# The opening of a fused attention and two-layer kernel: loads, first attentions, turns and g_hi rearranged

**Profiler page.** One profiled execution on the slowest core, in us unless ns is written; L12 is line 12 of the kernel. 1 busy time (PEld: TensorE's weight loads), 2 busy tenths in 40 slices (PEclk: granted clock), 3 DMA queues, 4 the chain that ended last, 5 costly groups with the idle time before them and its releaser, 6 DMA issues.

```text
span 1190.2 us, 24987 instructions
## 1 busy us (share of the span) xinstructions
PE 1121.5 (94%) x9725; PEld 927.3 (78%) x9725; DVE 731.4 (61%) x824; ACT 620.5 (52%) x648; POOL 71.6 (6%) x52
## 2 busy tenths in 40 slices
PE   1674999999999999999999999999999999999997
PEld 1454888888888888888888888888888888888885
DVE  5872847658474766747476675847567584755432
ACT  1353655464645546464554646464464646556543
POOL 7852100000000000000000000000000000000000
PEclk9786999999999999999999999999999999999999
DMA  6241010010101001010100101010010101000001
GB/s 187 62 109 44 2 48 14 10 43 8 45 13 46 13 12 44 8 43 13 46 13 13 44 7 42 13 46 13 18 41 7 42 12 46 13 13 14 2 6 22
DMA packets 80774, 36.83 MB, mean 31 GB/s; under 512 B 61683, under 2 KB 77427, under 8 KB 80625
## 3 DMA queue, kind: packets, MB, share of 16 engines
q1 hardware_dynamic: 79024, 36.35, 12.0%
q10 hardware_dynamic: 1728, 0.20, 0.1%
HBM read 24.30 MB, written 6.29 MB: 26 GB/s over the span
## 4 chain that ended last, share of the span: by engine, by line
PE 89%; DVE 3%; SPq 2%; POOL 1%; issue 1%; ACT 1%; DMA 1%; DVEq 0%; ACTq 0%; POOLq 0%
PE hidden L757 37%; PE acc L768 19%; PE acc L776 18%; PE acc L772 9%; PE hidden L761 5%; SPq L389 2%; DVE g_lo L593 1%; DVE g_hi L591 1%; POOL first L312 1%; POOL term L284 0%; DVE tail L266 0%; POOL tail L266 0%; PE hidden L849 0%; DMA raw<-term 0%; DVE attn L312 0%
## 5 line engine op out<-in xcount | busy, mean ns | idle before, releaser
L757 PE MATMUL hidden<-xin,win 64*128 64x512 f32 x4064 | 661.4, 388 | 21.4 <-DVE xin L606 21.0
L768 PE MATMUL acc<-g_hi,wout 64*128 64x512 f32 x2032 | 547.8, 389 | 11.3 <-DVE g_hi L591 7.3
L757 PEld LDWEIGHTS hidden<-xin,win 64*128 64x128 f32 x4064 | 477.4, 185 | 100.6 <-ACT first L475 21.4
L593 DVE TENSOR_TENSOR g_lo<-gate,g_hi 128x1024 fp32r<-128x1024 f32 x256 | 319.3, 1247 | 225.6 <-ACT g_hi L486 221.3
L768 PEld LDWEIGHTS acc<-g_hi,wout 64*128 64x128 f32 x2032 | 376.1, 185 | 53.5 <-issue 8.5
L776 PE MATMUL acc<-g_hi,wout 64*128 64x512 f32 x1016 | 313.9, 389 | 0.0
L776 PE MATMUL acc<-g_lo,wout 64*128 64x512 f32 x1016 | 313.9, 389 | 0.0
L772 PE MATMUL acc<-g_lo,wout 64*128 64x512 f32 x1016 | 313.3, 388 | 0.0
L475 ACT ACTIVATE first<-hidden 128x1024 f32<-128x1024 f32 x128 | 131.5, 1027 | 232.3 <-PE hidden L757 227.5
L482 ACT ACTIVATE gate<-hidden 128x1024 f32<-128x1024 f32 x128 | 131.6, 1028 | 215.9 <-PE hidden L757 215.2
L772 PEld LDWEIGHTS acc<-g_lo,wout 64*128 64x128 f32 x1016 | 188.4, 185 | 19.8
(11 more groups left out here) (78 smaller groups left out, 352.7 us busy)
## 6 DMA issues: line engine op xcount, KB each, us to landing
window<-x SPq DMA_DIRECT2D x14, 960.0 KB, 4.9
out<-work SPq DMA_DIRECT2D x372, 16.0 KB, 1.4
raw<-term SPq DMA_DIRECT2D x360, 16.0 KB, 1.8
work<-moe_w_out SPq DMA_DIRECT2D x8, 384.0 KB, 3.3
work<-moe_w_in SPq DMA_DIRECT2D x4, 512.0 KB, 7.1
work<-moe_w_in SPq DMA_DIRECT2D x8, 256.0 KB, 4.2
probs<-weight_gen SPq DMA_DIRECT2D x1, 1568.0 KB, 16.3
window<-x SPq DMA_DIRECT2D x2, 384.0 KB, 13.3
```

Source lines behind the costliest of these rows:

```text
L593: nc.vector.tensor_tensor(g_lo[:, s.k, :], gate[:, s.k, :], g_hi[:, s.k, :], ALU.subtract).then_inc(g_ready, 1)
L757: return nc.tensor.matmul(hidden[:, s.k, chunk, :], w[rows, wi, odd if chunk else even], xt[rows, xi, :], start=start, stop=stop)
L768: return nc.tensor.matmul(acc[b.acc][:, 0, :], wo[rows, 2 * b.j + c, wcols], g_hi[rows, b.k, c * N:(c + 1) * N], start=start, stop=False)
```

**Starting point.**

- median of 3 runs: 1188.94 us
- profiled execution: 1191.96 us, span 1190.2 us
- TensorE busy: 1121.5 us (94% of the span)
- VectorE busy: 731.4 us (61%)
- ScalarE busy: 620.5 us (52%)
- GpSimd busy: 71.6 us (6%), all in the first 125 us
- granted TensorE clock, mean: 0.98 of full

**Reference program.**

```
w = softmax(weight_gen, axis=-1)                 # 8 heads, 7 taps
x = sum over k of w[.., k] * x_pad[s + k]        # 24 columns per head
x = relu(x @ w_in1)**2 @ w_out1                  # 8192 tokens, 192 -> 2048 -> 192
h = x @ w_in2
out = (h * sigmoid(1.702 * h)) @ w_out2
```

**Change tried.**

- **Loads.** SP issues the logits of group 0 only, half of the halos, pieces 0 and 1, the logits of group 1, pieces 2 and 3, x of group 1 and the rest. ScalarE issues x of group 0 and the other halos. Each halo is cut into 48 and 15 rows.
- **Attention 0** is on VectorE alone, all four tokens, into `attn`. GpSimd has no attention.
- **Warm-up.** 10 products instead of 8, after the seventh step of attention 0 and not after its end.
- **Attention 1** is on VectorE, in parts ahead of pairs 0 to 5. TensorE turns group 1 as it does group 0, both now into the accumulator of RELU2; the step "turn", the 24 DMAs and the wait for them are gone for group 1. In TensorE's list the transposes stand between pairs 6 and 7.
- **Pieces.** VectorE splits pieces 0 to 4, GpSimd 5 to 15. ScalarE's high planes come in another order. TensorE waits for each piece of W_out of GELU where it needs it.
- **g_hi** of the eight pairs of group 0 is written by ScalarE, by a second Square from `first`.
- **Softmax.** Blocks for group 0, for group 1, and four of 14 tokens, started on VectorE after pairs 7, 8, 9 and 10; the exp stands on ScalarE behind the same pair.
- **Planes of x.** The 64 last columns land on the upper partitions: X_TWIN is copied first, X_REST is then copied from X_TWIN on ScalarE (x1_rest). VectorE's X_LO waits for X_HI alone in the rounds. Pairs 0 and 1 are issued by planes, with a wait before each.
- **Fold.** `upper` and `rest` lie in `raw`, so ScalarE's fold waits for x1_ready of the next group.

```diff
-WARM = 8
+WARM = 10
-    steps = [other("xT", 0, x=GELU)] + pairs(0, 5) + [other("turn", 1)] + pairs(5, 7)
-    steps += [other("xT", 1, x=RELU2)] + pairs(7, 11)
+    steps = [other("xT", 0, x=GELU)] + pairs(0, 7) + [other("xT", 1, x=RELU2)] + pairs(7, 11)
...
-        BY_POOL = (0, 1, *range(8, 16))
-        SPLIT_AFTER = {-1: (2,), 0: (3, 4), 1: (5,), 2: (6,), 3: (7, 8), 4: (9,), 5: (10,),
-                       6: (11, 12), 7: (13,), 8: (14,), 9: (15,)}
-        BLOCK_T = [(0, 8)] + [(t, t + (T - 8) // 4) for t in range(8, T, (T - 8) // 4)]
-        SOFTMAX_AFTER = {1: 1, 3: 2, 7: 3, 9: 4}
+        BY_POOL = tuple(range(5, 16))
+        HI_AFTER = {0: (4,), 1: (5,), 2: (6,), 3: (7,), 4: (8,), 5: (9,), 6: (10,), 7: (11,), 8: (12, 13),
+                    9: (14,), 10: (15,)}
+        LO_BEFORE = {0: (2,), 1: (3, 4)}
+        BLOCK_T = [(0, TG), (TG, 2 * TG)] + [(t, t + (T - 8) // 4) for t in range(8, T, (T - 8) // 4)]
+        SOFTMAX_AFTER = {7: 2, 8: 3, 9: 4, 10: 5}
+        ATTENTION_1_BEFORE = {0: (0, 1), 1: (1, 2), 2: (2, 5), 3: (5, 8), 4: (8, 11), 5: (11, 13)}
...
+        HALOS = [(b * HALF + p0, b * HALF + p1) for b in range(B) for p0, p1 in ((1, 49), (49, HALF))]
...
-            shuffle(1)
+            sp.wait_ge(attn_ready, 2)
             load_window(slice(FIRST, FIRST + (TG + PAD) * D))
...
+                    if opened and s.g == 0:
+                        if older:
+                            act.wait_ge(g_used, s.n - 1)
+                        nc.scalar.activation(g_hi[:, s.k, :], first[:, s.k, :],
+                                             ACT.Square).then_inc(hi_done[RELU2], 1)
...
-                    nc.scalar.activation(by_half(xt[:, X_HI, :]), main, ACT.Copy)
-                    nc.scalar.activation(by_half(xt[0:HALF, X_REST, :]), rest2, ACT.Copy).then_inc(x1_copied, 1)
+                    nc.scalar.activation(by_half(xt[:, X_HI, :]), main, ACT.Copy).then_inc(x1_hi, 1)
                     nc.scalar.activation(by_half(xt[HALF:P, X_TWIN, :]), rest2, ACT.Copy).then_inc(x1_twin, 1)
+                    act.wait_ge(x1_twin, s.g + 1)
+                    nc.scalar.activation(xt[0:HALF, X_REST, :], xt[HALF:P, X_TWIN, :],
+                                         ACT.Copy).then_inc(x1_rest, 1)
                 elif s.what == "fold":
                     act.wait_ge(g_used, s.after + 1)
-                    if opened:
-                        piece_split(act, 13)
-                    else:
+                    act.wait_ge(x1_ready, s.g + (1 if isinstance(s.g, int) else 2))
+                    if not opened:
                         act.wait_ge(rest_done, s.g)
...
+            act.dma_start(window[:, PAD:PAD + TG, :].rearrange("p t d -> p (t d)"),
+                          x_dram[:, 0:TG * D]).then_inc(halo_in, 16)
+            for p0, p1 in HALOS[2:]:
+                load_halo(act, p0, p1)
             exps(0)
-            hi_piece(0)
-            hi_piece(1)
+            for q in range(4):
+                hi_piece(q)
             act.wait_ge(consts, 2)
             for s in opening():
                 do(s, opened=True)
-                n = s.n if s.what == "pair" else -1 if s.g == 0 and s.what == "xT" else None
-                if n is not None:
-                    if n - 1 in SOFTMAX_AFTER:
-                        exps(SOFTMAX_AFTER[n - 1])
-                    for q in SPLIT_AFTER.get(n, ()):
+                if s.what == "xT" and s.g == 0:
+                    exps(1)
+                if s.what == "pair":
+                    for q in HI_AFTER.get(s.n, ()):
                         hi_piece(q)
+                    if s.n in SOFTMAX_AFTER:
+                        exps(SOFTMAX_AFTER[s.n])
...
-            attention(nc.vector, 0, attn0, 0, 0, TG - 1, attn_step, 0, attn_step)
-            dve.wait_ge(attn_step, STEPS + 1)
-            both_rest(nc.vector, 0, TG - 1).then_inc(attn_dve, 1)
+            attention(0, 0)
+            lo_piece(0)
+            softmax_start(1)
+            lo_piece(1)
             for s in opening():
+                if s.what == "pair":
+                    if s.n == 0:
+                        quotients(1, 2)
+                    for q in LO_BEFORE.get(s.n, ()):
+                        lo_piece(q)
+                    if s.n in ATTENTION_1_BEFORE:
+                        a, b = ATTENTION_1_BEFORE[s.n]
+                        if a == 0:
+                            dve.wait_ge(softmax_done, 2)
+                            dve.wait_ge(window_in, 16)
+                            dve.wait_ge(x_product_done, 1)
+                        attention(1, TG, (a, b))
                 do(s, opened=True)
...
+                if s.what == "pair" and s.n in SOFTMAX_AFTER:
+                    softmax_start(SOFTMAX_AFTER[s.n])
...
+                pe.wait_ge(x1_hi, 1)
+                both_chunks(W_HI, X_HI, start=True)
+                piece_split(pe, 0)
+                both_chunks(W_LO, X_HI)
+                pe.wait_ge(x1_ready, 1)
+                both_chunks(W_HI, X_LO)
+                pe.wait_ge(x1_rest, 1)
+                both_chunks(W_REST_HI, X_REST)
+                piece_split(pe, 1)
...
-            pe.wait_ge(attn_done, 1)
+            pe.wait_ge(attn_step, 7)
...
-            pe.wait_ge(attn_dve, 1)
-            x0_product()
             run(opening(), [], opened=True)
```

More of the change, by code:

```diff
@@ L147, in build @@
         warm = sb("warm", [P, 1])
[L149 to L150 removed]
+        upper = raw[0:HALF, 0, :]
+        rest = raw[0:HALF, 1, :]
         out_tokens = work[:, 0, :]
@@ L160, in build @@
         acc = [psum(f"acc{l}", [P, 2, N]) for l in (RELU2, GELU)]
-        logits_in = sem("logits_in")
-        logits_rest_in = sem("logits_rest_in")
+        logits_in = [sem(f"logits_in{b}") for b in range(3)]
         window_in = sem("window_in")
@@ L289, in build, with attention @@
         STORES = 16 * 24
-        def attention(eng, g, dst, row0, t0, t1, step, before, done, part=(0, 2 * K - 1)):
-            mine = slice(t0, t1)
-            total_in = dst[:, mine, 0:D]
+        def attention(g, row0, part=(0, 2 * K - 1)):
+            before = g * STEPS
+            total = attn[:, :, :]
             def mul(k):
-                to = term[:, k % 2, mine, :] if k else total_in
-                attention_mul(eng, g, k, to, row0, t0, t1).then_inc(step, 1)
+                to = term[:, k % 2, :, :] if k else total
+                attention_mul(nc.vector, g, k, to, row0, 0, TG).then_inc(attn_step, 1)
             for m in range(*part):
@@ L306, in attention @@
                     if k >= 2:
-                        eng.wait_ge(step, before + m)
+                        nc.vector.wait_ge(attn_step, before + m)
                     mul(k + 1)
@@ L310, in attention @@
                     k = min(k, K - 1)
[L311 to L317, removed]
+                    nc.vector.wait_ge(attn_step, before + 2 * k)
+                    last = nc.vector.tensor_tensor(total, total, term[:, k % 2, :, :], ALU.add)
+                    last.then_inc(attn_ready if k == K - 1 else attn_step, 1)
         def store(eng, g, quads, blocks=(0, 1, 2, 3, 4, 5)):
@@ L342, in _ @@
         def _(sp):
-            halo = PAD * D
             sp.sem_inc(out_done, STORES)
[L347 to L353, removed]
+            sp.dma_start(probs[:, 0:TG * LOGITS], wg_dram[:, 0:TG * LOGITS]).then_inc(logits_in[0], 16)
+            for p0, p1 in HALOS[:2]:
+                load_halo(sp, p0, p1)
             def load_piece(q):
@@ L367, in load_piece @@
                                  w_ins[layer][P:D, cols]).then_inc(piece_in[q % 4], 16)
-            for q in range(4):
+            for q in range(2):
+                load_piece(q)
+            sp.dma_start(probs[:, TG * LOGITS:2 * TG * LOGITS],
+                         wg_dram[:, TG * LOGITS:2 * TG * LOGITS]).then_inc(logits_in[1], 16)
+            for q in range(2, 4):
                 load_piece(q)
@@ L382, in shuffle @@
             def shuffle(g):
-                sp.wait_ge(x_turned, g)
+                sp.wait_ge(x_turned, g - 1)
                 for q in range(4):
                     for a in range(6):
-                        row = QUAD * (a % 4)
+                        row = QUAD * a if a < 4 else QUAD * (a - 2)
                         src = turned[QUAD * q:QUAD * q + QUAD, P * a:P * a + P]
@@ L424, in lo_piece @@
                     pool.wait_ge(piece_lo_pool, before + 2)
[L426 to L438, removed]
+            for q in BY_POOL:
                 lo_piece(q)
@@ L588, in do_pair @@
                     dve.wait_ge(squared, in_layer(s))
+                if s.layer == RELU2 and not (opened and s.g == 0):
                     if older:
@@ L725, in output_free @@
             def output_free(s, opened):
-                if opened and s.g == 0:
-                    piece_split(pe, pieces.index(("out", RELU2, s.j // 2)))
+                if s.layer == GELU or opened and s.g == 0:
```

(12 more changed lines are left out.)

91 lines of the change are left out of this document (37 added, 54 removed).

**Predicted.** TensorE bounds everything from pair 14 on, so only the opening counts: pair 14 at T+96 = 105.4 instead of 133.4, 28.0 us less, from the median 1188.94 to 1160.9 us; own range 1153 to 1169.

**Effect.** The kernel now needs 2.5% less time.

The changed kernel takes 1159.53 us, the median of 4 runs (1158.92 to 1160.69), against 1189.23 us of the kernel before on the same chip (4 runs, 1188.01 to 1190.64): ratio 0.9751, 95% interval 0.9734 to 0.9768. That is 29.7 us less; forecast were 1160.9 us and, by the median of 1188.94, 28.0 less.

What follows compares the result with a forecast made beforehand.

Steps and rivals of the forecast that it cites:

- T: Start of attention 0 on VectorE, released by the window's last load; taken as 9.4 us, bounds 7.5 and 11.5.
- Attention 0: In the opening: 7 multiplies and 6 adds on VectorE alone, 12.55 us.
- Pairs 2 to 7: Opening: VectorE with GpSimd is the bound, undisturbed times added to 34.8 us; with waits, x of group 1 at T+58.
- Pairs 8 to 11: Late opening: ScalarE's next relu waits behind VectorE's subtract and the exp; 7.0 us per pair instead of 4.31, GpSimd adding 1.5.
- Relu 11 to pair 14: End of opening: relu to g_lo 4.1 us, pair 13's last matmuls 2.85, one us for the clock; ends at T+96.
- What the exps' place costs: Late opening: exps right behind the same pair's work cost 12 us; with no waits T+84 instead of T+96.
- Turn of group 1: Before pair 8: 15.14 us of DMA issue, landing and VectorE transpose (0.97) leave the path; pair 8 at 67.4 against 104.67.
- Rounds: From pair 14 on: no engine sum that TensorE waits for changes; 4.312 us per pair, ScalarE's fold with 1.4 us slack.
- exps cost nothing: Rival, from pair 8: ScalarE never late enough, TensorE the bound; pair 14 at 93.4, 1148.9 us; chance 0.10.
- The clock stays low: Rival, pairs 2 to 13 and first round: low TensorE clock adds 7, 1 and 1 us; 1170 us; chance 0.15.
- A stall in each round: Rival: ScalarE's fold waiting for x1_ready stops TensorE in 14 rounds; at 2.5 us each 1196 us; chance 0.04.
- Group 1 turned too late: Rival, before pair 8: attention 1 blocked, TensorE turns group 1 late; T+66, 1169 us; no chance of its own.

Runs made afterwards that it cites:

- after_again: The changed kernel itself, unedited, run again beside its variants on one chip; 1160.02 us.
- exps_later: Changed kernel with the exp of each of the four late softmax blocks one pair later in ScalarE's list; 1153.09 us.
- softmax_early: Changed kernel with VectorE starting each of the four late softmax blocks one pair earlier, ScalarE's exps left in place; 1152.21 us.
- pieces_vector: Changed kernel with low planes of pieces 5, 6 and 7 on VectorE instead of GpSimd; 1159.18 us.
- softmax_early_hi10: As softmax_early, with ScalarE writing piece 10's high plane behind the planes of x of group 1, not ahead; 1152.56 us.
- shuffle_back: Changed kernel with group 1 turned as before the change (VectorE transpose, 24 DMAs), SP's last two piece loads behind them; 1174.36 us.

**Why the prediction was right, step by step.**

The time lies 1.4 us under the forecast, the gain is 29.7 for 28.0. Against the traces, where the sum was made, I forecast pair 14 at 105.4 and it is at 99.69: 5.7 us too late, of which the medians show only 1.7. Some of this closeness is luck: the traced execution before lay 2.7 us above its median and the one after 0.6 below, 3.3 us together, and the end lost 0.7 more. Without the 3.3 us of the two executions the forecast would have been 5.0 us off, still inside its range. The mechanism was right, some sizes were not.

- **T**: 9.4 taken, 8.17 measured, 1.2 of the 5.7. The sum by bytes left out how the rows are spread; with whole halos the step starts at 9.67, near the 9.4 by bytes, and cutting them gives 1.5 us. The forecast's estimate by the Trainium skill (DMA: Bandwidth & Descriptors), 9.0, was nearer than 9.4 and also too late.
- **Attention 0**: 12.55 us worked out, 12.0 measured (8.17 to 20.18). A multiply behind an add starts 0.98 us later and not 1.10. x ready at T+16.6 for T+17.2.
- **Pair 2** at T+22.1 for T+21.8.
- **Pairs 2 to 7**: relu 8 at T+60.8 for T+63.7, 2.9 us. VectorE was the bound, with GpSimd stretching it, as written. Its g_lo of pair 0 began at T+21.4 for T+22.6, and the stretches add to 8.9 us over the operations from 35.3 to 59 us, not the 11.0 of GpSimd's full work. Why less is open: VectorE has no idle time from 29.6 to 59.0 us in which a piece could have been free. Here the sum of both engines' times was an upper bound. X_LO, which VectorE makes out of PSUM at 61.24 us, took its undisturbed 0.69 us beside a piece of GpSimd (60.25 to 62.67), as the prediction supposed last for these pairs.
- **Pairs 8 to 11**: 7.0 us a turn worked out from one run of rows, 6.86 measured. The 1.5 us for GpSimd were too much: its pieces ran in VectorE's 2.93 us of idleness or were themselves the longer ones (2.25 us at 71.97 for 1.26), and no g_lo there is over 1.23 us. From relu 8 to relu 11, with fold and split, 22.7 for 24.4.
- **Relu 11 to pair 14**: 8.0 for 7.9. The us added for the clock came in this execution (pair 13 at 0.75) and not in after_again, where the distance is 7.0.
- **What the exps' place costs**: I wrote 12 us, against TensorE's pace. As a distance from that pace it was near: pair 14 starts 11.1 us after pair 8's start plus 6 x 4.31. As a price it was wrong: exps_later and softmax_early get 6.9 and 7.8 back, then VectorE with GpSimd is the bound. The step failed where I took TensorE for the next limit, as in pairs 2 to 7 I had not.
- **Turn of group 1**: named as the part that leaves the path; 14.3 us by itself (by the medians). The warm-up, called off the path, was worth 2.8 and not the whole of its 3.75 us.
- **Rounds**: no stall. 4.314 us a pair.

The rivals: *exps cost nothing* is refuted by exps_later. *The clock stays low* is refuted by a mean of 0.92 to 0.96 over the opening and by 4.31 us for most pairs; what came of it are the three short parts at 0.50 to 0.66, of which the last costs 1.0 us against after_again. *A stall in each round* isn't there; it would have been 14 waits on TensorE after 105 us, some 2.5 us each, and the table shows 1.5 us of idleness in 1034. *Group 1 turned too late*: the transposes start at 56.80, right behind pair 6.

Undone one at a time, the turn, g_hi, the warm-up and the halo cut give back 14.3 + 5.0 + 2.8 + 1.9 = 24.0 of the 29.7 us. Such parts need not add up, and the last is within the noise. The rest, attention 0 and 1 moved off GpSimd and the order of pieces, was not run by itself.

The version that beats both kernels is exps_later or softmax_early: 1153.1 and 1152.2 us, ratio 0.969 to before. The two are not told apart.

**What to carry to other kernels.**

When a long pause goes, walk every engine's list through the stretch behind it: here ScalarE's exps, harmless before, tied two engines into a turn of 6.86 us. When such a wait is taken away, price it against the next bound, engine sums and exclusion included, and not against the bottleneck of the steady state. Here two engines that stretch each other cost at most the sum of their times, and a piece of work moved by one step onto other operations cost nearly as much as it saved (pieces_vector, softmax_early_hi10). Compare single traces only after looking at the clock of each pair.

**What the runs showed of the hardware.**

- GpSimd stretches VectorE where both read: 2.03 for 0.95 us, 3.44 for 1.22. A GpSimd memset beside it stretches nothing (a g_lo of 1.22 us, two adds in 1.94).
- The same bytes as 63-row loads (first use at 9.67 us, one trace) land 1.0 to 1.7 us later than as 48 and 15 rows (7.94 to 8.64, eleven traces); with one queue for them the first use is at 8.29.
- After 17 us of idleness a pair took 6.34 us instead of 4.31 (80.17 to 86.51 in shuffle_back), behind a wait of 2.8 to 2.9 us pair 13 ran at a mean clock of 1.00 in one trace and of 0.59 to 0.75 in eight others, 5.93 to 8.37 us for the pair. Which it will be differs between executions of the same kernel (0.75 and 1.00 in the two traces of the changed one).
